# Opening units with their output in two steps, and reordered vector work around the first chunk

### Which function is being tuned?

```python
def _attn_ref(q, k, v):                     # q, k, v: (4, 8, 576, 64)
    q_d = q.reshape(B, H, Sd, factor, D).mean(axis=3)      # factor = 4, the same for k and v
    out_d = sm_attn(q_d, k_d, v_d)                          # softmax attention over 144 pooled rows
    out_up = np.repeat(out_d, factor, axis=2)
    mask = np.abs(pos[:, None] - pos[None, :]) < factor     # a band of 7
    scores = np.where(mask, scale * np.matmul(q, k.transpose(0, 1, 3, 2)), -1000000000.0)
    ...
    out_local = np.matmul(attn, v)                          # softmax of scores
    return (out_up + out_local).astype(np.float32)

def _moe_ref(x, w_in, w_out):               # x: (2304, 512), w_in: (512, 2048)
    h = x @ w_in
    ...
    g = np.where(pos, h, np.where(neg, 0.0, (h + beta) ** 2 / (4.0 * beta)))   # beta = 1, pos: h >= 1, neg: h <= -1
    return (g @ w_out).astype(np.float32)

def _moe2_ref(x, w_gate, w1, w2):           # 8 experts, 288 tokens each
    logits = x @ w_gate
    ...
    for e in range(E):                      # tokens are assigned greedily, in the order of descending logits
        mask = assigned == e
        h = np.maximum(x[mask] @ w1[e], 0.0)
        out[mask] = h @ w2[e]
```

### What does the change do?

The output of a unit becomes two functions with separate waits: `pe_out_local` waits for `vw` and `pT`, `pe_out_pooled` for `pdT` and `vp`. VectorE's pooled sums become two functions as well. In the opening units the reciprocals of the pooled sums (`dve_rdend`) stand between the two, and all pieces and `dve_first_x` stand behind the mask. ScalarE copies `pdT` right behind `pT`. VectorE's `xT` of units 1 to 3 gets a wait for VectorE's own split of the one before. `WARM_SCORES` is 5 instead of 8. In chunk 0 the parts of units that belong to step 1 come ahead of that step's work on ScalarE and VectorE. The scaling of `thr` moves from ahead of chunk 0 to behind the last chunk with a unit.

```diff
-        def pe_out(pe, n, T, k, b):
-
-            pe.wait_ge(pdT_ready, n + 1)
-            pe.wait_ge(vp_ready, n + 1)
+        def pe_out_local(pe, n, T, k, b):
+
             pe.wait_ge(vw_loaded[b], VLOADS * k + VLOADS)
             pe.wait_ge(pT_first, n + 1)
             pe.wait_ge(pT_second, n + 1)
...
+        def pe_out_pooled(pe, n, T):
+
+            pe.wait_ge(pdT_ready, n + 1)
+            pe.wait_ge(vp_ready, n + 1)
             for i in range(2):
...
         def act_chunk(act, c, units, first=False, more=True):
             for s in range(STEPS):
+                if first and s == FIRST_PLAN[0]["turn_p"]:
+                    act_units(act, c, units, s)
...
-                act_units(act, c, units, s)
+                if not first or s != FIRST_PLAN[0]["turn_p"]:
+                    act_units(act, c, units, s)
...
                     act_pT(act, n, T)
+                    act_pdT(act, n, T)
                     for i in EARLY_PIECES[n][1:]:
                         act_piece(act, i)
-                    act_pdT(act, n, T)
...
+                    if n > 1:
+                        dve.wait_ge(xs_lo, n - 1)
                     if n:
                         dve_xT(dve, n - 1, other)
                     dve_dtop(dve, n, T)
                     dve_rden(dve, n, T)
                     dve_kT(dve, n + 1, other)
-                    dve_pool(dve, n + 1)
+                    dve_pool_k(dve, n + 1)
                     dve_rdend(dve, n)
+                    dve_pool_q(dve, n + 1)
+                    dve_pT(dve, n, T)
+                    dve_mask(dve, n + 1, other)
                     if n:
                         dve_first_x(dve, n - 1)
-                    dve_piece(dve, EARLY_PIECES[n][0])
-                    dve_pT(dve, n, T)
-                    dve_mask(dve, n + 1, other)
-                    for i in EARLY_PIECES[n][1:]:
+                    for i in EARLY_PIECES[n]:
                         dve_piece(dve, i)
...
-WARM_TURN, WARM_SCORES = 5, 8
+WARM_TURN, WARM_SCORES = 5, 5
```

More of the change, by code:

```diff
@@ L333, in dve_kT, with dve_pool_k @@
             dve.tensor_copy(kT[:, :].rearrange("m (b t) -> m b t", b=2), both(T + 2, S // 2)).then_inc(kT_ready, 1)
-        def dve_pool(dve, n):
+        def dve_pool_k(dve, n):
             dve.wait_ge(kT_ready, n + 1)
@@ L339, in dve_pool, with dve_pool_q @@
                               AX.X, ALU.add).then_inc(pooled, 1)
+        def dve_pool_q(dve, n):
             dve.wait_ge(qT_ready, n + 1)
@@ L435, in pe_units @@
                 if s == at["out"]:
-                    pe_out(pe, n, TM, k, b)
+                    pe_out_local(pe, n, TM, k, b)
+                    pe_out_pooled(pe, n, TM)
         def act_units(act, c, plan, s):
@@ L454, in dve_units @@
                     dve_kT(dve, n, TM)
-                    dve_pool(dve, n)
+                    dve_pool_k(dve, n)
+                    dve_pool_q(dve, n)
                 if s == at["scores"]:
@@ L584, in dve_chunk @@
             for s in range(STEPS):
+                if first and s == FIRST_PLAN[0]["turn_p"]:
+                    dve_units(dve, c, units, s)
                 if s < FC:
@@ L606, in dve_chunk @@
                     dve_split_x(dve, c + 1)
-                dve_units(dve, c, units, s)
+                if not first or s != FIRST_PLAN[0]["turn_p"]:
+                    dve_units(dve, c, units, s)
             dve.wait_ge(y_ready, YT * c + 2)
@@ L838, in _ @@
                 dve_kT(dve, 0, AT[0])
-                dve_pool(dve, 0)
+                dve_pool_k(dve, 0)
+                dve_pool_q(dve, 0)
                 dve.wait_ge(mask_ready, 1)
@@ L863, in _ @@
                 dve_rdend(dve, EARLY)
+                dve_chunk(dve, 0, FIRST_PLAN, first=True)
+                with dve.Fori(1, MIXED) as c:
+                    dve_chunk(dve, c, PLAN)
+                dve_chunk(dve, MIXED, PLAN[0:1])
                 dve.wait_ge(con_ready, 7)
@@ L868, in _ @@
                 t.then_inc(thr_scaled, 1)
[L869 to L872, removed]
-                dve_chunk(dve, MIXED, PLAN[0:1])
                 for there, name in zip(routing_constants(A[3]), ("rev", "zero", "three", "alive", "weight")):
@@ L899, in _ @@
                     pe_turn_pd(pe, n, T)
-                    pe_out(pe, n, T, n // 2, n % 2)
+                    pe_out_local(pe, n, T, n // 2, n % 2)
+                    pe_out_pooled(pe, n, T)
                 pe.wait_ge(xT_ready, EARLY + 1)
```

1 line of the change is left out of this document (added).

### What does the profiler show before the change?

One profiled execution on the slowest core, in us unless ns is written; L12 is line 12 of the kernel. 1 busy time (PEld: TensorE's weight loads), 2 busy tenths in 40 slices (PEclk: granted clock), 3 DMA queues, 4 the chain that ended last, 5 costly groups with the idle time before them and its releaser, 6 DMA issues. The chain is left out here.

```text
span 903.9 us, 21193 instructions
## 1 busy us (share of the span) xinstructions
PE 836.0 (92%) x7650; PEld 757.4 (84%) x7650; DVE 527.1 (58%) x1424; ACT 404.6 (45%) x999; POOL 319.4 (35%) x327
## 2 busy tenths in 40 slices
PE   5977999999999999999999999936999999999995
PEld 4867878888888888888898989826999999999985
DVE  6675885666556656764434443356756766766520
ACT  3444653444444444544444444402354454454451
POOL 5551221122112202211000000006587787786881
PEclk9987999999999999999999999965999999999998
DMA  8774432132321320311101000006426525625610
GB/s 200 178 176 144 122 91 78 42 71 83 77 64 39 90 77 23 80 52 37 48 1 48 0 23 2 0 24 213 163 79 214 201 64 211 215 52 208 223 44 27
DMA packets 100390, 85.49 MB, mean 95 GB/s; under 512 B 64753, under 2 KB 72945, under 8 KB 100337
## 3 DMA queue, kind: packets, MB, share of 16 engines
q1 hardware_dynamic: 97264, 75.34, 28.5%
q0 software_dynamic: 3072, 9.44, 3.6%
HBM read 70.60 MB, written 14.16 MB: 94 GB/s over the span
## 5 line engine op out<-in xcount | busy, mean ns | idle before, releaser
L470 PE MATMUL PS<-xs,W 128*128 128x256 f32 x1728 | 236.4, 287 | 2.8 <-DVE xs L557 2.8
L470 PEld LDWEIGHTS PS<-xs,W 128*128 128x128 f32 x1728 | 224.1, 190 | 14.3 <-issue 6.7
L470 PE MATMUL PS<-W,g 128*128 128x512 f32 x864 | 227.6, 400 | 4.5 <-DVE g L597 4.2
L470 PEld LDWEIGHTS PS<-W,g 128*128 128x128 f32 x864 | 154.3, 190 | 38.4 <-DVE g L597 9.9
L564 ACT ACTIVATE scratch<-PS,minus 128x256 f32<-128x256 f32 x144 | 68.3, 474 | 227.2 <-DVE scratch L588 227.2
L588 DVE TENSOR_SCALAR scratch<-PS 128x256 f32<-128x256 f32 x144 | 61.0, 424 | 120.9 <-PE PS L470 120.7
L391 POOL TENSOR_TENSOR P<-P,top 128x640 f32<-128x640 f32 x16 | 22.9, 1430 | 258.3 <-DVE top L349 258.3
L1363 POOL TENSOR_TENSOR w1s<-w1r,w1s 128x512 fp32r<-128x512 f32 x64 | 80.4, 1287 | 27.7 <-ACT w1s L1269 27.5
L1186 PE MATMUL PS<-exs,w1s 128*128 128x288 f32 x256 | 82.3, 321 | 3.5 <-DVE ehs L1322 2.9
L1379 POOL TENSOR_TENSOR w2s<-w2r,w2s 128x512 fp32r<-128x512 f32 x64 | 80.8, 1285 | 10.3 <-ACT w2s L1293 10.2
L1186 PE MATMUL PS<-ehs,w2s 128*128 128x288 f32 x256 | 80.5, 314 | 1.1 <-POOL w2s L1379 1.1
(11 more groups left out here) (177 smaller groups left out, 1415.0 us busy)
## 6 DMA issues: line engine op xcount, KB each, us to landing
w1r<-in_moe_w SPq DMA_DIRECT2D x16, 1024.0 KB, 6.2
w2r<-in_moe_w SPq DMA_DIRECT2D x16, 1024.0 KB, 7.1
qn<-in_q SPq DMA_DIRECT2D x32, 144.0 KB, 4.1
kn<-in_k SPq DMA_DIRECT2D x32, 144.0 KB, 4.3
vd<-in_v SPq DMA_DIRECT2D x16, 288.0 KB
xt<-xT SPq DMA_DIRECT2D x16, 288.0 KB, 2.3
y<-scratch SPq DMA_DIRECT2D x18, 256.0 KB, 2.2
vw<-in_v SPq DMA_DIRECT2D x68, 64.0 KB, 2.4
```

The costliest lines, as they stand in the source:

```text
L470: r = pe.matmul(psum, wsel(w[i]), xsel(x[j]), start=first and t == 0, stop=last and t == 2)
```

### How long did it take before?

| | |
|---|---|
| runs | 907.56, 909.56, 909.68 us; median 909.56 |
| profiled execution | 905.58 us, of which the span is 903.9 us |
| TensorE busy | 836.0 us (92% of the span) |
| VectorE, ScalarE, GpSimd busy | 527.1, 404.6, 319.4 us |
| pooled output products end, units 0 to 3 | 26.58, 39.54, 52.67, 64.20 us |
| first product of chunk 0 | 66.98 us |
| mean TensorE clock of the span | 0.963 of full |

### What was expected?

TensorE, 92% busy, was taken as the bound, with time to win in the opening. Opening -6.4, first chunk -3.6, thr +0.1 gave -9.9, cut by 0.9 to -9.0: 900.6 us median, range 898.0 to 904.0.

### Faster or slower?

Change in run time: -1.0%.

The changed kernel takes 899.12 us in the median of 5 runs (897.14 to 899.79), the kernel before 908.04 us (904.54 to 909.68, 5 runs). The ratio is 0.9899, with a 95% interval from 0.9872 to 0.9926. In a second comparison it was 898.78 against 906.61 us, ratio 0.9921 (0.9898 to 0.9944). That is 8 to 9 us less between the medians, and the two intervals together allow 5 to 12. The profiled execution of the changed kernel took 899.67 us, with a span of 897.9 us.

The account below looks back on a forecast made before the run.

Parts of the forecast that it names:

- signs of being wrong: Opening: long turn waits on kn, xT over one us behind od, low clock 33 to 48, or shift gone by 440 us.
- The split of the output: Units 0 to 3: local products start at the end of Pd's turn, without waiting for pdT; 0.8 us gained each.
- Reciprocals and Pd: Opening: rdend 0.66 us earlier; with remainders moved, Pd ready 1.7 us earlier, ending stalls of 0.41 and 1.7 us.
- Remainders behind the mask: Opening: they meet GpSimd's centring; xT 1.0 us late in unit 1, 2.3 if GpSimd gets in between.
- Fillers: Ahead of the scores: 10 records instead of 16 save 0.7 us a unit at the faster clock, 0.5 in unit 1.
- the rival by which fewer fillers keep the clock low: Units 1 to 3: clock stays low through all ten filler records; slower by 4 us, 913.6 us; chance 5%.
- as a rival had it: Opening: loads set the pace, both loaded units losing 1.5 us more than allowed; 903.6 us; chance 15%.
- The split's bound for the chunks: Chunks: the extra wait costs between nothing and 0.02 us in each of 28 units, +0.6 at most.
- Clock: Unit 2: without its two stalls TensorE would not fall to 1.2 GHz, worth 1.4 us; half was discounted.
- Start of the chunk: Ahead of chunk 0: centring ends 1.1 us after unit 3's output, adding 0.5 to the 2.78 us wait.
- Chunk: Chunk 0: thr scaling leaves and pT comes ahead of step 1; fourth clamp at 81.3 against 84.91, 3.6 us gained.
- That is -1.3: Head of chunk 0: without the 2.40 us thr scaling, the first clamp starts at 69.25 instead of 70.60.

Follow-up runs that it names:

- split_undone: The changed kernel, but the local output products wait for pdT and vp as before; 899.58 us, ratio 0.9911.
- rdend_back: The changed kernel, but with both pooled sums ahead of the reciprocals in the opening, as before; 901.23 us, ratio 0.9927.
- pieces_back: The changed kernel, but xs remainder and first weight remainder ahead of pT again, the second behind the mask; 898.11 us, ratio 0.9913.
- thr_front: The changed kernel, but thr scaled ahead of chunk 0 as before; one profiled execution, span 899.2 us.
- second look at the changed kernel: The changed kernel run and profiled again with nothing altered; ratio 0.9921 against the kernel before, span 900.6 us.
- the first look: First profiled execution of the kernel before, nothing altered; 905.58 us, span 903.9 us.
- second look at before: The kernel before profiled once more, nothing altered; span 902.9 us.
- early_only: The kernel before with all edits of the opening units and none of chunk 0; 901.21 us against 906.61, ratio 0.9938.
- fillers_8: The changed kernel, but with 8 filler products ahead of the scores instead of 5; 900.66 us, ratio 0.9932.

### Why was the prediction right?

The total, 9.0 us forecast and 8.9 and 7.8 us between the medians, is right; its terms were off in both directions, and that the sum came out so near owes much to luck. Unit by unit it took 1.0, 1.6, 2.9 and 1.4 us off units 0 to 3 and put 0.5 on ahead of the chunk; the means of the table show 1.5, 0.3, 0.5 and 3.2 off, and 0.3 on. So the gain that was laid on unit 2 came in unit 3, where the forecast had loads hold up what the higher clock gives. The marks of the traces add up to 7.1 us, and what the medians have beyond that no mark accounts for. Two of its own signs of being wrong came true in the changed kernel: `xT` starts 2.55 us behind `od`, and the clock is low from 42 to 48 us; and the chunk starts at 65.45, not near 60.5.

- The split of the output did in place what was said, 0.83 us in each unit. Its worth in time was over-estimated: 3.3 us were summed, and split_undone isn't measurably slower; about 0.9 is left by the traces in units 2 and 3. What queues behind the pooled products is the turn two units on, and that waits for `xT` or loads. The forecast named that queue, and then said nothing in it was wanted sooner; it should have asked what would be late next.
- Reciprocals and Pd: right. All stalls of the turn of Pd are gone and Pd takes 1.14 us (forecast 1.24). Its cause, that no remainder gets in ahead of Pd, holds; but two edits were made for it, and either alone does it (rdend_back, pieces_back).
- Remainders behind the mask: right in kind and too small in size. The forecast had `xT` 1.0 us late in unit 1, or 2.3 if GpSimd gets in between. GpSimd did, with vp's sums as well, which the sum had left out: `xT` starts 2.55 us behind `od` in the changed kernel, and TensorE waited 2.53 us for it in five profiles, 2.38 in thr_front, 1.88 in rdend_back, 0.96 in split_undone. In units 2 and 3, where a late `xT` was put at nothing, it starts 0.9 and 0.6 us behind `od`. The rule of the Trainium skill ("SBUF — State Buffer", section "SBUF: two separate sides"), that the loser stands still for the winner's whole operation, agrees with the 1.70 and 1.59 us for sums that take 0.72 alone: the 0.98 and 0.87 more are less than one remainder of 1.22. The forecast had given the contest to VectorE by it. In the trace neither side kept it: the durations fit a port that changed hands from one operation to the next, with both queues stretched.
- Fillers: 0.7 us a unit wasn't to be seen, and the rival by which fewer fillers keep the clock low didn't come: with 8 of them the clock fell at the same place.
- Loads: they were a wait, as a rival had it, for unit 2 in the changed kernel and for unit 4 in pieces_back, but didn't set the pace alone; SyncE's issuing, which the forecast didn't count as a queue of its own, filled the whole round in pieces_back. The split's bound for the chunks was reckoned with 28 units; there are 16, of which 12 run there (0.2 us, not 0.6).
- Clock: half a gain of 1.4 us was taken. The executions show both cases, and it decides some 3 us of the opening: from the output of unit 0 to that of unit 2 it is 25.8 us in the second look at the changed kernel and 22.4 in thr_front, with waits on `xT` of 2.53 and 2.38 us and none on loads in both.
- Start of the chunk: 0.5 us more wait was forecast, 3.27 against 2.78 came; the other two executions of the old opening have 3.12.
- Chunk: 3.6 forecast; 3.2 against the first look, 1.9 in the mean. The step that failed is "That is -1.3" for `thr`, which is worth at most 0.3 in thr_front: the first look's 2.40 us was one where GpSimd held an operation up, and most of it hid behind the first, slow products anyway (first clamp 3.62 us after the first product, against 3.00 in the second look and 2.73 in the changed kernel). The rest, pT ahead of the clamp, carried the gain.
- `thr` at 442 us: no cost, as said.

One reading of the rows was wrong too: the Pd start 0.15 us ahead of the weight remainder was taken to speak against "whoever starts first". In both rows that were compared the split of `xs` had begun before either:

```profile
33.34 0.39 DVE L557 TENSOR_TENSOR xs<-xT,xs 128x256 fp32r<-128x256 f32 x1
...
59.12 0.39 DVE L557 TENSOR_TENSOR xs<-xT,xs 128x256 fp32r<-128x256 f32 x1
```

Behind it Pd and the weight remainder meet, and either can be the one that is not held up: the remainder at 33.51 (Pd 2.37 us), Pd at 59.28 (1.24). In the second look at before it is Pd in unit 1 (1.24) and the remainder in unit 3 (Pd 2.37), the other way round.

### What carries over to other kernels?

When a stall in front of an in-order engine is removed, price the next thing in its queue: here three edits shortened a unit's output, and each was worth only what `xT` and the loads behind it let through. And that queue may be on an engine that computes nothing: SyncE, issuing eight loads in 5.2 to 6.4 us, had no pause left in pieces_back. Background work that has to go somewhere on a busy engine belongs where neither the engine's next consumer nor the neighbour sharing its port is due; "behind the mask" was clear of one and in the way of two. And where the clock can fall behind a wait (here of 0.6 to 3 us), one profile isn't a measure of a stage: take several, or compare marks that don't lie in it.

### What did the runs show of the hardware?

The same instruction order ended the opening anywhere within 4.4 us (61.28 to 65.67), and the traces differ in where TensorE's granted clock was at its low level: in early_only nowhere between 36 and 56 us, in the changed kernel from 42 to 48 us. The dense part has this too. All 14 executions wait 0.59 us at 138 to 147 us, ahead of a turn of q, and in seven of them the clock falls there for a few us; all wait 0.58 or 0.59 at 200 to 208 us, and in three of these seven (thr_front, fillers_8, rdend_back) it falls again, to 0.60 from 200 to 204 us in thr_front. The stretch between the two turns follows it: 301.7 us in the seven without a fall, 302.6 to 302.7 in the four with one, 303.5 in the three with two, so about 0.9 us for each.

The granted clock in the stretches reads 1.00 from the start until the first recorded change. In the kernel before it is 1.00 from 26 to 28 us, while 10 filler records take 2.48 us there and 1.37 later: so early, the duration tells the level. A tiny VectorE operation can take 1.27 us beside a GpSimd one of 1.26 us, and 0.10 to 0.17 otherwise (`rdend`, line 375, with 4 elements in each partition): the time of a small record says nothing until its neighbour is looked at.
